# Two dense layers on one core: the products of the first and the second layer alternate in TensorE's order

## The diff under test

While both layers have work (chunks 6 to 1023) the six products of a step are issued alternately, one of the first layer, one of the second, each with its own waits ahead of its first product. Operands, accumulation order within a bank, buffers, the lag of six chunks and the code of the other engines stay as they are; the first six and the last six steps still use `hidden` and `back`.

```diff
+            def hidden_and_back(q):
+
+                b, n = q // FC % 2, q - LAG
+                i, j, p = n // FC, n % FC, n // 2
+                f, o = f_ps[:, q % FR, 0:W], o_ps[:, i % 2, 0:W]
+                z_high, z_low = zh[:, b, 0:W], zl[:, b, 0:W]
+                g_high, g_low = gh[:, p % GP, n % 2, 0:W], gl[:, p % GP, n % 2, 0:W]
+                if q >= FR:
+                    pe.wait_ge(gf_ready, q - FR + 1)
+                pe.matmul(f, weight(W1H, q % FC), z_high, start=True, stop=False)
+                if n % 2 == 0:
+                    pe.wait_ge(gl_pool if p % 2 else gl_dve, p // 2 + 1)
+                if j == 0 and i >= 2:
+                    pe.wait_ge(o_evac, i - 1)
+                pe.matmul(o, weight(W2H, j), g_high, start=(j == 0), stop=False)
+                pe.matmul(f, weight(W1H, q % FC), z_low, start=False, stop=False)
+                pe.matmul(o, weight(W2H, j), g_low, start=False, stop=False)
+                pe.matmul(f, weight(W1L, q % FC), z_high, start=False, stop=True).then_inc(f_ready, 1)
+                mm = pe.matmul(o, weight(W2L, j), g_high, start=False, stop=(j == FC - 1))
+                if j == FC - 1:
+                    mm.then_inc(o_ready, 1)
+
             for q in range(CHUNKS + LAG):
                 i, j = q // FC, q % FC
-                if q < CHUNKS:
-                    if j == 0:
-                        pe.wait_ge(z_ready, i + 1)
+                if q < CHUNKS and j == 0:
+                    pe.wait_ge(z_ready, i + 1)
+                if q < LAG:
                     hidden(q)
-                if q >= LAG:
+                elif q < CHUNKS:
+                    hidden_and_back(q)
+                else:
                     back(q - LAG)
```

## The program it belongs to

```python
# x, v: (2, 12480, 128); L = 2 * 12480
u = x * v
h_filt = (np.maximum(pos_emb @ w1, 0.0) @ w2) * np.exp(-0.01 * np.arange(12480))[:, None]
y = np.fft.irfft(np.fft.rfft(u, n=L, axis=1) * np.fft.rfft(h_filt, n=L, axis=0)[None], n=L, axis=1)[:, :S]
z = (x * y).reshape(24960, 128)
h = z @ w_in                                        # 128 -> 2048
g = np.maximum(h, 0.0) + alpha * np.minimum(h, 0.0)
out = g @ w_out                                     # 2048 -> 128
```

## Baseline

| what | value |
|---|---|
| median of 3 runs | 1681.81 us (1680.03 to 1682.69) |
| profiled execution: its time, its span | 1680.55 us, 1678.8 us |
| TensorE busy (share of the span) | 1649.4 us (98%) |
| VectorE, ScalarE, GpSimd busy | 80%, 71%, 29% |
| granted TensorE clock, 1200 to 1300 us | 1.00 |
| first-layer products, lines 591, 592, 593 | 1024 each, mean 343, 342, 341 ns |
| second-layer products, lines 603, 604, 605 | 1024 each, mean 337, 341, 340 ns |
| TensorE's waits from 560 us to the end | 2.1 us, all for GpSimd's `gl` |

### Its profile

The page is one execution under the profiler, slowest core; times in us unless marked ns, Lnnn a source line. Parts: engine busy times, 40 slices in busy tenths (PEclk is TensorE's granted clock), DMA queues, the critical chain, the costliest instruction groups (busy, mean ns, idle before and its releaser), DMA issues.

```text
span 1678.8 us, 26726 instructions
## 1 busy us (share of the span) xinstructions
PE 1649.4 (98%) x9390; PEld 1589.0 (95%) x9390; DVE 1342.1 (80%) x2124; ACT 1191.1 (71%) x2265; POOL 484.4 (29%) x262
## 2 busy tenths in 40 slices
PE   9999999999799999999999999999999999999998
PEld 7899788888599999999999999999999999999998
DVE  5756899899678878887888888887888788888886
ACT  2344677677467777777777777777777777777776
POOL 0000000000034443443444444443344444443343
PEclk9999999999899999999999999999999999999999
DMA  8878679996611121111111121112111121112100
GB/s 205 255 239 284 202 211 309 283 289 176 176 41 45 45 69 46 45 45 55 52 45 44 49 66 45 45 45 59 49 45 45 50 64 45 45 45 60 47 20 15
DMA packets 158913, 167.70 MB, mean 100 GB/s; under 512 B 10432, under 2 KB 136924, under 8 KB 158780
## 3 DMA queue, kind: packets, MB, share of 16 engines
q1 hardware_dynamic: 158268, 165.75, 33.6%
q10 hardware_dynamic: 512, 0.25, 0.1%
HBM read 115.17 MB, written 50.79 MB: 99 GB/s over the span
## 4 chain that ended last, share of the span: by engine, by line
PE 95%; DMA 2%; issue 1%; DVE 1%; ACT 1%; SPq 0%; POOL 0%; POOLq 0%; ACTq 0%; DVEq 0%
PE f_ps L592 11%; PE o_ps L604 11%; PE f_ps L591 11%; PE f_ps L593 11%; PE o_ps L605 11%; PE o_ps L603 11%; PE a_ps L510 7%; PE b_ps L561 4%; PE x_ps L536 4%; PE x_ps L537 4%; PE x_ps L538 4%; PE y_ps L582 3%; PE y_ps L581 3%; DMA bd<-Bs 1%; PE a_ps L494 1%
## 5 line engine op out<-in xcount | busy, mean ns | idle before, releaser
L864 DVE SCALAR_TENSOR_TENSOR gf<-ng,oma,f_ps 128x390 f32<-128x390 f32 x1024 | 611.9, 619 | 161.3 <-ACT ng L708 153.3
L474 POOL TENSOR_TENSOR gl<-gf,gh 128x780 fp32r<-128x780 f32 x256 | 483.9, 1890 | 873.4 <-ACT gh L712 873.4
L708 ACT ACTIVATE ng<-f_ps 128x390 f32<-128x390 f32 x1024 | 501.7, 490 | 206.6 <-PE f_ps L593 191.4
L712 ACT ACTIVATE gh<-gf 128x780 fp32r<-128x780 f32 x512 | 438.6, 857 | 70.5 <-DVE gf L864 66.1
L591 PE MATMUL f_ps<-zh,wa 128*128 128x390 f32 x1024 | 351.7, 343 | 1.9 <-DVE zl L854 1.9
L592 PE MATMUL f_ps<-zl,wa 128*128 128x390 f32 x1024 | 350.0, 342 | 0.0
L604 PE MATMUL o_ps<-gl,wa 128*128 128x390 f32 x1024 | 349.2, 341 | 0.0
L593 PE MATMUL f_ps<-zh,wa 128*128 128x390 f32 x1024 | 349.0, 341 | 0.0
L605 PE MATMUL o_ps<-gh,wa 128*128 128x390 f32 x1024 | 348.5, 340 | 0.0
L603 PE MATMUL o_ps<-gh,wa 128*128 128x390 f32 x1024 | 345.3, 337 | 2.1 <-POOL gl L474 2.1
L869 DVE TENSOR_TENSOR gl<-gf,gh 128x780 fp32r<-128x780 f32 x256 | 248.9, 972 | 66.4 <-ACT gh L712 58.5
(11 more groups left out here) (61 smaller groups left out, 1855.0 us busy)
## 6 DMA issues: line engine op xcount, KB each, us to landing
xvb<-in_xv SPq DMA_DIRECT2D x64, 392.0 KB
fm<-dft SPq DMA_DIRECT2D x91, 256.0 KB, 3.1
bd<-Bs SPq DMA_DIRECT2D x91, 256.0 KB, 3.5
pq<-bd SPq DMA_DIRECT2D x124, 182.0 KB
spill<-sp_sb SPq DMA_DIRECT2D x72, 192.0 KB, 3.9
A<-spill SPq DMA_DIRECT2D x36, 384.0 KB, 5.2
xgb<-in_xg SPq DMA_DIRECT2D x64, 195.0 KB, 3.0
out<-ob SPq DMA_DIRECT2D x64, 195.0 KB, 2.1
```

What stands on the lines that cost most here:

```text
L474: pool.tensor_tensor(gl[:, p % GP, :, 0:W], gf[p % FP][:, :, 0:W], gh[:, p % GP, :, 0:W].bitcast(F32), ALU.subtract).then_inc(gl_pool, 1)
L708: act.activation(ng[:, q % NR, 0:W], f_ps[:, q % FR, 0:W], ACT.Relu, scale=-1.0).then_inc(ng_ready, 1)
L712: act.activation(gh[:, p % GP, :, 0:W], gf[p % FP][:, :, 0:W], ACT.Copy).then_inc(gh_ready, 1)
L864: dve.scalar_tensor_tensor(gf[p % FP][:, q % 2, 0:W], ng[:, q % NR, 0:W], oma[:, j:j + 1], f_ps[:, q % FR, 0:W], ALU.mult, ALU.add).then_i ...
```

## Expected

TensorE was taken to set the time from 560 us to the end; about 0.3 us a tile, 20 us, plus up to 0.4 us in the tail, gave 1701 us, 8 in 10 between 1681 and 1713.

## Measured

Slower: a run takes 2.3% more time than it did.

The changed kernel takes 1720.27 us (median, 1718.21 to 1721.04), against 1681.21 us for the kernel before in the same runs: a ratio of 1.0232, 95% interval 1.0217 to 1.0247, so 39 us slower.

The account below looks back on a forecast made before the run.

Parts of the forecast that it names:

- the path: Second-layer wait 0.36 us earlier, first-layer signal 0.36 us later; chunks 14 and 15 have 0.27 us to spare; slower 0.72.
- the size: Loss from the late low half of chunks 14 and 15: about 0.3 us a tile, 20 us.
- No gain from changing banks: On TensorE, products start 0.18 us apart inside a bank and across banks, so writing another bank next gains nothing.
- the discount: Idle time of ScalarE and VectorE takes up some of the 0.45 us, leaving about 0.3 us a tile.
- the worst case: Pair of chunks 14 and 15 late by 0.72 - 0.27 = 0.45 us in each of 64 tiles: 29 us.
- The pair before would share the stall rather than add to it: The pair ahead of chunks 14 and 15 adds no stall of its own to the worst case of 29 us.
- The 0.4 us in the tail: At the kernel's end, up to 0.4 us more on top of the 20 us.

Follow-up runs that it names:

- the one attempt: Changed kernel with lag of eight chunks, five buffers for the halves, and VectorE's pair sum and pair difference issued earlier: 1740.10 us, ratio 1.0350.

## Review

### Why the prediction was half right: the path was found, the size was not

**The main cause.** The change costs 39 us because TensorE waits for GpSimd's low half twice in each tile: 126 waits, 43.9 us on the weight loads, of which about 37 us reach the products, where the kernel before had 2.8 us. Moving the two signals (the wait for the low half earlier, the signal of the first layer later) in the old order, three products and three, gave 1721.6 us with the same 126 waits; the change gave 1720.3. The alternation of banks has no part in it. About 23 us come from the moved signals alone, and about 16 from the low half itself, which the shifted schedule made longer.

**No gain from changing banks: right.** The forecast read from the kernel before that products start 0.18 us apart both inside a bank and across the bank change. After the change, with every product in another bank than the one ahead of it, it is still 0.18 us.

**The path: right.** The forecast was that the last product of the first layer comes 0.36 us later in its step, the wait for the low half 0.36 us earlier, and that this takes more than the 0.27 us which the pair of chunks 14 and 15 had to spare. The early wait alone gave 1686.8 us and the late signal alone 1685.5, a few microseconds over the kernel before: that is what 0.36 against 0.27 us a tile leaves. Both together cost 40 us.

**The size: wrong, in two terms.** The first is the discount. The forecast worked out 0.72 - 0.27 = 0.45 us a tile as the worst case and then took 0.3, on the ground that ScalarE and VectorE have idle time which absorbs some of it. With VectorE's pair sum issued one chunk earlier, so that it no longer collides with GpSimd's low half (told of below), a tile took 19.24 us against 18.86, or 0.38 us longer, and the kernel 23 us longer: nearly all of the worst case. The chain from TensorE's signal to the low half had no idle time of its own to give. In the kernel before it runs as follows: ScalarE's negative part of chunk 14 (from 1198.71 us) and the high half behind it (from 1199.19), two operations of VectorE, which are the low half of chunks 12 and 13 and the activation of chunk 15 (the first of the two that the second line holds), then the pair's own high half (from 1201.62) and GpSimd's low half (from 1202.56). VectorE's two:

```profile
1200.08 0.97 DVE L869 TENSOR_TENSOR gl<-gf,gh 128x780 fp32r<-128x780 f32 x1 [0.22 <-ACT gh L712]
1200.97 1.15 DVE L864 SCALAR_TENSOR_TENSOR gf<-ng,oma,f_ps 128x390 f32<-128x390 f32 x2
```

No operation of this chain starts more than 0.1 us after the one before it ended, so idle time elsewhere on those engines was no cushion.

The second term was missing. The worst case of 29 us held GpSimd's operation at its old length, and it grew from 1.90 to 2.10 us. The first wait of a tile holds up chunk 16's first-layer products, and in the trace VectorE's pair sum (an input of the next tile's small products), issued behind that chunk's activation, runs later against GpSimd: it starts 0.33 us ahead of the low half of chunks 14 and 15, where it was 0.53. Both read two operands from SBUF, and GpSimd is slowed. With the pair sum one chunk earlier the operation took 1.88 us and the kernel 1704.6 us: 16 of the 39 us go with the collision. This puts the time above the upper bound of the forecast's range (1713 us), which the first term alone would not have done (1681 + 23).

"The pair before would share the stall rather than add to it" holds where the pair sum is one chunk earlier: the two stalls of a tile there, 0.29 and 0.08 us by the lengths of the steps (1.36 and 1.15 us against 1.07), add up to 0.37 us, the one shortage. In the changed kernel the collision brings the second back to 0.29 us. The 0.4 us in the tail did not come; the last wait is 1.9 us in both kernels.

What stays open: with a lag of eight chunks the alternating kernel lost the waits for the low half but took 1693.7 us, with a wait for VectorE's pair difference in its place. That removing this wait too brings back the time of before was not shown, since the one attempt ran into the collision.

### What to carry to other kernels

When instructions on the engine that bounds the time are reordered, read off for each semaphore how far its signal moves back and its wait moves forward, and compare the sum with the time to spare of the tightest use; each move alone can be almost free and the two together not. Take the whole shortage if the chain between them runs without idle time, and don't discount it for idle time elsewhere on those engines. Then look at which VectorE and GpSimd operations the shift newly lays side by side.

### What the runs showed of the hardware

**VectorE and GpSimd hold each other up, and which one is held up goes by the order of start.** A VectorE operation with two SBUF operands that began 0.33 us ahead of GpSimd's lengthened GpSimd's by 0.2 us (1.89 to 2.10), for an overlap of 0.35. One that began 0.08 us after GpSimd's took 2.35 us in place of 0.68 and ended only after GpSimd had. VectorE's activation, with one operand in PSUM, ran beside GpSimd at its usual 0.62 us. The Trainium skill, page "SBUF — State Buffer", section "Who interferes with whom", says that a VectorE instruction with two SBUF inputs contends with a GpSimd instruction that reads SBUF, and that the order of issue decides which of them blocks. These traces agree in both directions (1.89 to 2.10 us, and 0.68 to 2.35). An overlap of up to 0.16 us at the start of GpSimd's operation, as in the kernel before, lengthened it by 0.04 us at most.

**Short waits hide in the views.** Stalls of 0.05 us a tile don't appear among the waits and are seen only in the distance between starts; waits of 0.35 us appear on the weight load and not on the matmul, make the step 0.29 us longer, and leave TensorE at 98% busy.
